# The second batch element's Fourier mixing moved behind a layer 1, and normalisation in halves

**Profile.** One profiled execution on the slowest core, in us unless ns is written; L12 is line 12 of the kernel. 1 busy time (PEld: TensorE's weight loads), 2 busy tenths in 40 slices (PEclk: granted clock), 3 DMA queues, 4 the chain that ended last, 5 costly groups with the idle time before them and its releaser, 6 DMA issues.

```text
span 422.3 us, 6302 instructions
## 1 busy us (share of the span) xinstructions
PE 397.0 (94%) x2470; PEld 379.1 (90%) x2470; DVE 224.7 (53%) x425; ACT 147.7 (35%) x317; POOL 112.9 (27%) x102
## 2 busy tenths in 40 slices
PE   4589897989999999999999999979999999999997
PEld 2368796889999999999989999969899999999997
DVE  5579988457474464214890335796865143241330
ACT  5665756516433213101460251443223032140220
POOL 5459674525321300000130059673000000000000
PEclk9859897789999999999999999997999999999999
DMA  6477655622222000000320034721000000000001
GB/s 205 132 208 217 190 174 171 193 71 81 77 66 86 25 17 0 11 17 6 109 64 31 23 83 119 257 61 67 2 1 2 34 14 17 31 2 31 17 0 47
DMA packets 18608, 31.22 MB, mean 74 GB/s; under 512 B 2612, under 2 KB 10756, under 8 KB 18580
## 3 DMA queue, kind: packets, MB, share of 16 engines
q1 hardware_dynamic: 14116, 20.97, 15.8%
q10 hardware_dynamic: 4464, 9.87, 8.0%
HBM read 26.86 MB, written 3.97 MB: 73 GB/s over the span
## 4 chain that ended last, share of the span: by engine, by line
PE 77%; DVE 6%; POOL 3%; DMA 3%; issue 2%; ACT 1%; SPq 1%; DVEq 0%; POOLq 0%
PE ps L562 28%; PE ps L543 20%; PE ps L664 3%; PE ps L546 3%; PE ps L545 3%; PE ps L445 3%; DMA eAb<-ea_scratch 3%; PE ps L421 3%; PE ps L646 3%; PE ps L504 3%; PE ps L522 2%; PE ps L482 2%; DVE fold L1135 2%; PE ps L430 1%; POOL qs L1300 1%
## 5 line engine op out<-in xcount | busy, mean ns | idle before, releaser
L814 ACT ACTIVATE h_hi<-ps 128x384 fp32r<-128x384 f32 x88 | 43.3, 492 | 146.9 <-PE ps L546 146.9
L1080 DVE SCALAR_TENSOR_TENSOR h_lo<-ps,h_hi 128x384 fp32r<-128x384 f32 x88 | 48.5, 552 | 60.0 <-ACT h_hi L814 59.9
L1086 DVE TENSOR_TENSOR xt<-ps,xt 128x320 f32<-128x320 f32 x24 | 11.7, 488 | 75.7 <-PE ps L562 75.7
L562 PE MATMUL ps<-ch_hi,h_hi 128*128 128x320 f32 x144 | 45.4, 315 | 0.0
L562 PE MATMUL ps<-ch_hi,h_lo 128*128 128x320 f32 x144 | 44.5, 309 | 0.0
L562 PE MATMUL ps<-ch_lo,h_hi 128*128 128x320 f32 x144 | 44.5, 309 | 0.0
L562 PE MATMUL ps<-m_hi,h_hi 128*128 128x320 f32 x120 | 37.3, 311 | 0.0
L562 PE MATMUL ps<-m_hi,h_lo 128*128 128x320 f32 x120 | 37.1, 309 | 0.0
L562 PE MATMUL ps<-m_lo,h_hi 128*128 128x320 f32 x120 | 37.1, 309 | 0.0
L445 PEld LDWEIGHTS ps<-vs,S 128*128 128x128 f32 x192 | 28.0, 216 | 7.3 <-issue 3.7
L543 PE MATMUL ps<-uT_hi,ch_hi 128*128 128x384 f32 x96 | 33.1, 344 | 0.8 <-DVE h_lo L1080 0.8
(11 more groups left out here) (153 smaller groups left out, 967.6 us busy)
## 6 DMA issues: line engine op xcount, KB each, us to landing
stage<-in_ch ACTq DMA_DIRECT2D x11, 384.0 KB, 3.6
stage<-in_m ACTq DMA_DIRECT2D x11, 320.0 KB, 3.0
vs<-in_vs SPq DMA_DIRECT2D x12, 168.0 KB, 2.7
kT<-in_kT SPq DMA_DIRECT2D x24, 80.0 KB
qz<-in_qT SPq DMA_DIRECT2D x24, 80.0 KB
og<-in_o SPq DMA_DIRECT2D x12, 160.0 KB, 3.8
ks<-in_ks SPq DMA_DIRECT2D x12, 160.0 KB, 3.2
x_scratch<-xt SPq DMA_DIRECT2D x12, 160.0 KB, 1.8
```

Source lines behind the costliest of these rows:

```text
L562: mm = pe.matmul(bank, h[hx][:, f, i * P:(i + 1) * P], w[wx][:, f], start=(f == 0 and hx == 0 and wx == 0), stop=(f == FCH[k] - 1 and hx = ...
L814: act.activation(h[0][:, f], h_bank(k, f), ACT.Relu).then_inc(hhi_done, 1)
L1080: dve.scalar_tensor_tensor(out=h[1][:, f], in0=h_bank(k, f), scalar=0.0, in1=f32(h[0][:, f]), op0=ALU.max, op1=ALU.subtract).then_inc(hlo_ ...
```

**Starting point.**

| | before |
|---|---|
| time, median of 2 runs | 421.48 us (420.15 to 422.8) |
| time of the profiled execution | 424.12 us |
| its span | 422.3 us |
| TensorE busy (matmul) | 397.0 us, 94% |
| VectorE busy | 224.7 us, 53% |
| ScalarE busy | 147.7 us, 35% |
| GpSimd busy | 112.9 us, 27% |
| share of the chain that ended last on TensorE | 77% |
| mean granted clock of TensorE | 0.956 |

**Task.**

```python
X = np.fft.fft(x, axis=1)
X = np.fft.fft(X, axis=2)
mixed = np.real(X).astype(np.float32)
u = x + mixed
mu = np.mean(u, axis=-1, keepdims=True)
var = np.mean((u - mu) ** 2, axis=-1, keepdims=True)
un = (u - mu) / np.sqrt(var + 1e-06)
ch = np.maximum(un @ w_ch1, 0.0) @ w_ch2
return (u + ch).astype(np.float32)
```

**Change tried.** After the mixing of batch element 0, block 4 is transposed and its layer 1 runs; then comes the mixing of batch element 1, then the transposes of block 5 and layer 2 of block 4. Mean, square root and normalisation are done for three tiles at a time. The last fold steps of batch element 1 and the normalisation of block 5 are put between the hidden chunks of layer 1. The two tiles `UT` of batch element 1 get another place, over the fold's buffers, so their writer waits for the fold's last reader.

```diff
@@ -107,8 +106,8 @@
     seq = [at(f"seq_{x}", R_T + n * 10240, [P, 2560], F32R) for n, x in enumerate(("hi", "lo"))]
 
     h = [at(f"h_{x}", R_H + n * 18432, [P, 12, TOK], F32R) for n, x in enumerate(("hi", "lo"))]
-    UT = [[at(f"UT_{x}{b}", R_H + b * 18432 + n * 9216, [P, NM, S], F32R) for n, x in enumerate(("hi", "lo"))]
-          for b in range(B)]
+    UT = [[at(f"UT_{x}{b}", ((R_H, R_H + 9216), (R_A, R_A + 40640))[b][n], [P, NM, S], F32R)
+           for n, x in enumerate(("hi", "lo"))] for b in range(B)]
     g_f, g_i, g_m, g_A = [at(f"g_{n}", R_H + 20480 + 3072 * j, [GR, S]) for j, n in enumerate("fimA")]
     g_ah = at("g_ah", R_H + 20480 + 3072 * 4, [GR, S], F32R)
     g_bh = at("g_bh", R_X1 + 6144, [GR, S], F32R)
@@ -533,8 +532,8 @@
                         pe.wait_ge(o_done, (2, 5)[k - 1])
                 if k > 0 or f >= 3:
                     pe.wait_ge(hlo_done, n - 2 if f >= 3 else FBASE[k])
-                if n == FBASE[NBLK]:
-                    pe.wait_ge(r_done, NT - 2)
+                if k == NBLK and f in (1, 2):
+                    pe.wait_ge(r_done, NC - 2 + f)
                 bank = h_bank(k, f)
                 cols = slice(f * P, (f + 1) * P)
                 i = 0
@@ -635,6 +634,8 @@
                         q = 2 * NM * b + 2 * m + half
                         if q >= 4:
                             pe.wait_ge(Ulo_done, q - 3)
+                        if q == 2 * NM + 1:
+                            pe.wait_ge(hlo_done, FBASE[NBLK] + FCH[NBLK])
                         bank = S1_BANK[q % 4]
 
                         for group in (((2 + 2 * half, 0, 256, 0), (3 + 2 * half, 256, 256, 0)),
@@ -666,18 +667,19 @@
                                        stop=(m == NM - 1 and ux == 1))
                     if m == NM - 1:
                         mm.then_inc(s2_done, 1)
-                    if b == 1 and jp == 1 and m == NM - 1:
-                        turn(NBLK)
 
             lo_split(pe, N_DFT - 1)
-            for b in range(B):
-                sequence_dft(b)
-                channel_dft(b)
+            sequence_dft(0)
+            channel_dft(0)
+            turn(NBLK)
             for k in range(NBLK, 2 * NBLK):
                 if k == NBLK:
                     lo_split(pe, N_M1 - 1)
                 for f in range(FCH[k]):
                     layer1_part(k, m1, f)
+                if k == NBLK:
+                    sequence_dft(1)
+                    channel_dft(1)
                 if k + 1 < 2 * NBLK:
                     turn(k + 1)
                 if k == NBLK:
@@ -887,12 +889,19 @@
                 rows_ = MC[m][1]
                 q = 2 * NM * b + 2 * m + half
                 act.wait_ge(s1_done, q + 1)
+                if b == 1:
+                    act.wait_ge(eolo_done, NM * B)
                 act.activation(UT[b][0][0:rows_, m, half * TOK:(half + 1) * TOK],
                                S1_BANK[q % 4][0:rows_, 0:TOK], ACT.Copy).then_inc(Uhi_done, 1)
 
-            def deviations(b):
-                act.wait_ge(ln_step, LN_STEPS * b + 2 * NC)
-                act.activation(std[:, :], mv[:, :, 1], ACT.Sqrt, bias=eps[:, 0:1]).then_inc(std_done, 1)
+            def deviations(k):
+
+                first = k % 2 * TPB
+                act.wait_ge(ln_step, 2 * TPB * (k + 1))
+                if k >= 2:
+                    act.wait_ge(rstd_done, k - 1)
+                act.activation(std[:, first:first + TPB], mv[:, first:first + TPB, 1], ACT.Sqrt,
+                               bias=eps[:, 0:1]).then_inc(std_done, 1)
 
             for n in range(N_DFT, N_M1):
                 split_more(n)
@@ -900,24 +909,27 @@
                 for half in range(2):
                     U_hi(0, m, half)
                 split_more(N_M1 + m)
-            for n in range(N_M1 + NM, len(PIECES)):
-                split_more(n)
-            folds_hi(1)
-            for m in range(NM):
-                for half in range(2):
-                    U_hi(1, m, half)
-                if m == 0:
-                    deviations(0)
-                if m == 2:
-                    double(NBLK)
+            deviations(0)
+            double(NBLK)
             turned_hi(NBLK)
             for k in range(NBLK, 2 * NBLK):
                 for f in range(FCH[k]):
                     hidden_hi(k, f)
-                    if k == NBLK and f == 1:
+                    if k == NBLK and f == 0:
                         deviations(1)
+                    if k == NBLK and f == 5:
+                        folds_hi(1)
+                    if k == NBLK and f in (6, 7):
+                        split_more(N_M1 + NM + f - 6)
+                    if k == NBLK + 1 and f == 1:
+                        deviations(2)
+                        deviations(3)
                     if f == 8 and k + 1 < 2 * NBLK:
                         double(k + 1)
+                if k == NBLK:
+                    for m in range(NM):
+                        for half in range(2):
+                            U_hi(1, m, half)
                 if k + 1 < 2 * NBLK:
                     turned_hi(k + 1)
@@ -1237,41 +1249,52 @@
                 dve.tensor_tensor(xt[:, tile], R_BANK[n % 4][:, 0:DM], xt[:, tile], ALU.add).then_inc(r_done, 1)
                 dve.wait_ge(r_done, n + 1)
                 if n > 0:
-                    dve.wait_ge(ln_step, LN_STEPS * b + 2 * jp)
+                    dve.wait_ge(ln_step, 2 * n)
                 dve.bn_stats(stats[:, :], xt[:, tile]).then_inc(ln_step, 1)
-                dve.wait_ge(ln_step, LN_STEPS * b + 2 * jp + 1)
+                dve.wait_ge(ln_step, 2 * n + 1)
+                if b > 0:
+                    dve.wait_ge(un_done, jp + 1)
                 dve.bn_aggr(mv[:, jp], stats[:, :]).then_inc(ln_step, 1)
 
             def normalize(b, jp):
 
                 tile = b * NC + J1[jp]
-                if jp == 0:
-                    dve.wait_ge(std_done, b + 1)
-                    dve.reciprocal(rstd[:, :], std[:, :]).then_inc(ln_step, 1)
-                    dve.wait_ge(ln_step, LN_STEPS * (b + 1))
+                if jp % TPB == 0:
+                    k = 2 * b + jp // TPB
+                    dve.wait_ge(std_done, k + 1)
+                    if b > 0:
+                        dve.wait_ge(un_done, TPB * (k - 1))
+                    dve.reciprocal(rstd[:, jp:jp + TPB], std[:, jp:jp + TPB]).then_inc(rstd_done, 1)
+                    dve.wait_ge(rstd_done, k + 1)
                 dve.tensor_scalar(un[:, b * NC + jp], xt[:, tile], mv[:, jp, 0:1], rstd[:, jp:jp + 1], ALU.subtract,
                                   ALU.mult).then_inc(un_done, 1)
 
             fold_tokens(1, 2)
-            for m, steps in enumerate(((3,), (4, 5, 6), (7, 8, 9))):
+            for m, steps in enumerate(((3,), (4,), (5, 6))):
                 U_lo(0, m)
                 for step in steps:
                     fold_tokens(1, step)
-            for jp in range(NC):
+            for jp in range(TPB + 1):
                 mixed(0, jp)
-            for m in range(NM):
-                U_lo(1, m)
-                for jp in (2 * m, 2 * m + 1):
-                    normalize(0, jp)
-            for jp in range(NC):
-                mixed(1, jp)
-                if jp == 1:
-                    turned_lo(NBLK)
+            for jp in range(TPB):
+                normalize(0, jp)
+            for jp in range(TPB + 1, NC):
+                mixed(0, jp)
+            turned_lo(NBLK)
             for k in range(NBLK, 2 * NBLK):
                 for f in range(FCH[k]):
                     hidden_lo(k, f)
-                    if k == NBLK and f >= 2 and f < 2 + NC:
+                    if k == NBLK and f in (0, 2, 4):
+                        fold_tokens(1, 7 + f // 2)
+                    if k == NBLK and f in (5, 6, 7):
+                        normalize(0, f - 2)
+                    if k == NBLK + 1 and f >= 2 and f < 2 + NC:
                         normalize(1, f - 2)
+                if k == NBLK:
+                    for m in range(NM):
+                        U_lo(1, m)
+                    for jp in range(NC):
+                        mixed(1, jp)
                 if k + 1 < 2 * NBLK:
                     turned_lo(k + 1)
                 output(k)
@@ -1354,9 +1377,11 @@
             for n in range(N_ATT, N_DFT):
                 split_lo(n)
             folds_lo(0)
-            for n in range(N_DFT, len(PIECES)):
+            for n in range(N_DFT, N_M1 + NM):
                 split_lo(n)
             folds_lo(1)
+            for n in range(N_M1 + NM, len(PIECES)):
+                split_lo(n)
 
 
 def kernel(q, k, v, i_gate, f_gate, o_gate, moe_w_tok1, moe_w_tok2, moe_w_ch1, moe_w_ch2,
```

More of the change, by code:

```diff
@@ L39 @@
 FOLD_PART = [slice(0, P), slice(2 * P, 3 * P), slice(P, 2 * P)]
-LN_STEPS = 2 * 6 + 1
 FOLD_STEPS = 18
@@ L229, in build @@
         sem("s1_done"), sem("Uhi_done"), sem("Ulo_done"), sem("s2_done"), sem("r_done"))
-    ln_step, std_done, un_done = sem("ln_step"), sem("std_done"), sem("un_done")
```

(1 more changed line is left out.)

**Estimate beforehand.** TensorE was taken to bound the kernel where the change acts. Gaps alone gave +0.3 to +1.3 us; with the clock, between up to 1.3 us slower and 2 to 3 us gained, weighed to about 1 us less: 420.4 us, range 417.8 to 423.0.

**After the run.** Change in run time: +0.75%.

The changed kernel is slower by 0.75%: 425.1 us median of 18 runs against 422.54 us of 17 runs of the kernel before, a ratio of 1.0075 with a 95% interval of 1.0047 to 1.0104. Beside each other on another chip it was 426.25 against 422.25 us, a ratio of 1.0099 (1.0067 to 1.013). Only runs within 1.5% of a kernel's fastest enter a ratio, so it can differ from the ratio of the medians, most of all where one or two runs are unusually fast, as in the first set of runs of the kernel before under the experiments (415.6 and 416.29 us, median 423.18).

A forecast was written before the change was run, and what follows sets the result against it.

The forecast's parts named there:

- The old gaps: TensorE's 0.95 and 1.37 us waits for VectorE's fold while the first batch element is mixed; both should go, 2.3 us.
- A new gap of 2.6 us: Before layer 1 of the first block: VectorE's 3.3 us, under 1 us covered by transposes, leaves TensorE idle 2.6 us.
- One microsecond lost: In layer 1, the 3.52 us fold may delay a hidden chunk's low part behind three PSUM banks: one more microsecond.
- The clock: Behind 2.6 us of idleness: same fall, 3.4 us paid again, up to 1.3 us slower; no fall, 2 to 3 us gained.
- the old fall of the clock: After the two mixing waits in the kernel before, TensorE's granted clock is 0.57 for 8 us, costing 3.4 us.
- The strongest way to the other side: At the start of layer 1, the new gap brings the clock's fall and fold stalls follow: 423 us.

**Why the prediction was wrong.**

It said 420.4 us, within 417.8 to 423.0, a little faster; the kernel took 425.1 us and is 0.75% slower. Of these 4.7 us, 1.1 us lie in the base: it counted from 421.48 us, the median of two runs of the kernel before, and 17 runs give 422.54 us. The rest is the change itself, 1 us less by the forecast and 2.6 us more by the medians.

**Main cause of the slowdown.** In the sequence mixing of batch element 1, which now follows a layer 1, TensorE stands still for 2.38 us at the second product, and works at half clock for 3.4 us shortly after, which costs 1.7 us. The product waits for all ten hidden chunks, 0 to 9, of layer 1, although the PSUM bank it writes to was last read for chunk 7. The last chunk is late because two of VectorE's normalisations, put between the chunks, meet GpSimd's split of the fold and take 1.76 and 1.48 us instead of 0.45, and because ScalarE makes the copy `twice` of the normalised tiles, for the next block's transposes, ahead of the last chunk's high part. With the normalisations moved to where GpSimd is idle the wait was 0.3 us; with only ScalarE's copy moved behind the last chunk it was 1.8 us. With the product's wait made exact, for chunk 7 and not for chunk 9, and nothing else changed, the kernel took a median of 422.49 us beside 426.25 us for the changed kernel and 422.25 us for the kernel before, all on one chip.

**The old gaps go, 2.3 us: right.** The prediction expected that TensorE's two waits for VectorE in the mixing, 0.95 and 1.37 us, vanish when the last fold steps move away. Neither is left.

**A new gap of 2.6 us between the transposes of block 4 and its layer 1: right, and its size by luck in part.** It measured 2.60 us. But the prediction gave VectorE one and a half mixings and the low parts behind the last channel product, 3.3 us, and the transposes somewhat under 1 us of cover. VectorE had 3.8 us to do, since three normalisations held two mixings up, and TensorE had 1.4 us of its own, a wait of 0.19 us and 1.2 us of transposes. Both were short by about 0.5 us and cancel.

**One microsecond lost where the 3.52 us fold delays a hidden chunk: wrong, and this is the step that failed.** The prediction feared up to 1 us where a piece of the fold, put between the chunks of layer 1, makes a low part late. It priced that piece at its time in the kernel before, where GpSimd was splitting weights beside it. In its new place GpSimd is idle, the fold takes 1.21 us, and no chunk waits for it. The normalisations, 0.45 us in layer 1 of the kernel before, went the other way: 1.76 and 1.48 us. The sum carried durations to a new place without asking what GpSimd does there, and it had no term at all for the wait with which the second mixing takes over a bank of layer 1. That term is 2.38 us of idleness and 1.7 us of clock: 4.1 us, against the 0 to 1 us foreseen.

**The clock: seen, and mis-sized.** The prediction said that the new gap of 2.6 us may bring the old fall of the clock again, 3.4 us, or none, and weighed the two. The fall came and cost 1.7 us; with products that compute nothing put into the gap, layer 1 ran at full clock and the part that the change acts in was 1.56 us shorter. A second fall, behind the gap that was not foreseen, made the sum 3.4 us again.

**The sum as measured.** Between the two output additions that enclose the change, in one execution of each kernel: idle time went from 2.32 to 5.17 us, +2.85 us; half clock from 3.4 to 3.3 us, no change; the whole grew by 3.28 us, from 60.66 to 63.94 us. The 0.4 us that are left are not placed. They are not from the second gap: the kernel with the exact wait has 2.79 us idle and one fall of 1.7 us, 1.3 us less than before, and this part of it is 0.85 us shorter, again 0.4 us off. So without the missed wait the forecast of 1 us less would have come close in this part. That the kernel with the exact wait would be a gain over the kernel before is not shown: its ratio was 1.003, with an interval of 0.9994 to 1.0067, which lies above what 0.85 us less would give (0.998). The clock's fall in this part lasted 6.8 us in the one trace of the kernel before; whether it is shorter in its other executions stays open.

**The strongest way to the other side was named with 423 us, too low.** It was a fall of the clock at the start of layer 1 together with stalls by the fold. It had the right sign and the clock, but the wrong stall.

**What to carry to other kernels.**

When work is moved between engines' instructions, read from the profile what the neighbours do at the new place, and price the work again there: here a fold fell from 3.52 to 1.21 us and a normalisation rose from 0.45 to 1.76 us. When a stage is put behind another one, list the first instructions of the new stage with what each waits for; a wait that counted all ten chunks, where the bank was free after chunk 7, cost 4 us here. And where the parts ahead of a change scatter by microseconds, compare the stretch that the change acts in, and not spans.

**What the runs showed of the hardware.**

- VectorE's normalisation (one SBUF tile of 128x320 fp32 in, one out, two scalars per partition) took 0.44 to 0.45 us alone and 1.76 and 1.48 us while GpSimd subtracted 128x768 tiles of 1.84 to 2.05 us each; the two slow ones ended 0.18 to 0.19 us behind a GpSimd instruction. Low parts that read PSUM took 0.55 us beside the same GpSimd instructions. Moved to a place where GpSimd was idle, all three took 0.44 to 0.45 us.
- TensorE's clock did not answer equal gaps equally. Behind the same first gap of 2.60 us layer 1 ran at half speed for 3.4 us in one kernel and for some 6 us in another, that differs only in the order of VectorE's work later on; behind the second gap it fell after 2.38 us of idleness and did not after 1.8 us. The Trainium skill, page "TensorE: Matmul & The Clock Gate", section "What's actually happening", says that the engine's recent activity sets its clock to one of two levels; the granted clock of 0.50 and 1.00 in the windows above agrees. So one trace gives the clock's price of one gap only roughly: for gaps of 1.8 to 2.6 us it was 0, 1.7 and some 3 us here.
